# First loads of k and q issued by two queues, the first chunk in two tiles, tau's load behind them

### What is the reference?

```python
def _attn_ref(q, k, v, tau):                      # q, k, v: 1 x 6016 x 256
    qn = q / (np.linalg.norm(q, axis=1, keepdims=True) + 1e-06)
    kn = k / (np.linalg.norm(k, axis=1, keepdims=True) + 1e-06)
    s = kn.transpose(0, 2, 1) @ qn / tau
    s = s - s.max(-1, keepdims=True)
    a = np.exp(s)
    a /= a.sum(-1, keepdims=True) + 1e-09
    return (v @ a)
...
h = x @ w_in; x = np.maximum(0.01 * h, h) @ w_out             # 256 -> 2048 -> 256
x = (sigmoid(x @ w_gate) * (x @ w_val)) @ w_out2              # 256 -> 1536 -> 256
```

### What does the change do?

SyncE no longer loads tau first. It loads the first chunk as two loads of one tile (256 KB), each with a semaphore of its own, then chunks 2 and 4, and then tau. ScalarE's queue issues the loads of chunks 1, 3 and 5 before ScalarE's first work. TensorE starts on the first tile when that tile is there, and ScalarE squares the first chunk when both are. All later loads remain as they were.

```diff
+            def load_first_chunk():
+
+                for t, loaded in enumerate((kq_in[0], kq_first)):
+                    sp.dma_start(kq[:, 0, t:t + 1, :], kq_in_dram[:, bass.ds(t, 1), :]).then_inc(loaded, 16)
...
-            sp.dma_start(tau_c[:, 0:1], tau.partition_broadcast(P)).then_inc(tau_in, 16)
...
-            for slot in range(KQ_SLOTS):
+            load_first_chunk()
+            for slot in range(2, KQ_SLOTS, 2):
                 load_chunk(0, slot)
+
+            sp.dma_start(tau_c[:, 0:1], tau.partition_broadcast(P)).then_inc(tau_in, 16)
...
         def _(act):
+            for slot in range(1, KQ_SLOTS, 2):
+                act.dma_start(kq[:, slot, :, :],
+                              kq_in_dram[:, bass.ds(slot * CHUNK, CHUNK), :]).then_inc(kq_in[slot], 16)
...
                 act.wait_ge(kq_in[slot], 16 * (r + 1))
+                if c == 0:
+                    act.wait_ge(kq_first, 16)
...
                 for t in range(n):
+                    if first and t > 0 and not split:
+                        pe.wait_ge(kq_first, 16)
```

More of the change, by code:

```diff
@@ L186, in build @@
         gv_in = [sem(f"gv_in{n}") for n in range(2)]
+        kq_first = sem("kq_first")
         kq_in = [sem(f"kq_in{n}") for n in range(KQ_SLOTS)]
```

### What does the profiler show before the change?

One profiled execution on the slowest core, in us unless ns is written; L12 is line 12 of the kernel. 1 busy time (PEld: TensorE's weight loads), 2 busy tenths in 40 slices (PEclk: granted clock), 3 DMA queues, 4 the chain that ended last, 5 costly groups with the idle time before them and its releaser, 6 DMA issues.

```text
span 1083.2 us, 13878 instructions
## 1 busy us (share of the span) xinstructions
PE 1076.2 (99%) x4888; PEld 904.1 (83%) x4888; DVE 819.2 (76%) x1251; ACT 578.6 (53%) x995; POOL 162.4 (15%) x166
## 2 busy tenths in 40 slices
PE   9999999999999999999999999999999999999998
PEld 8978878888888888887888888888888888899898
DVE  6898789986678776568787567877667877766877
ACT  7886665555454445454545455444555444545443
POOL 6441225510002210002120000221000111000000
PEclk9999999999999999999999999999999999999999
DMA  8724633444234333243433423333422343422430
GB/s 321 281 79 170 238 127 131 166 174 138 103 107 141 132 132 113 101 141 102 136 104 104 138 102 136 112 132 103 141 102 103 136 136 105 142 102 100 143 130 34
DMA packets 30437, 144.55 MB, mean 133 GB/s; under 512 B 3232, under 2 KB 4256, under 8 KB 30368
## 3 DMA queue, kind: packets, MB, share of 16 engines
q1 hardware_dynamic: 30368, 143.67, 38.1%
HBM read 119.14 MB, written 24.51 MB: 133 GB/s over the span
## 4 chain that ended last, share of the span: by engine, by line
PE 95%; DVE 2%; ACT 1%; issue 1%; DMA 0%; SPq 0%; DVEq 0%; ACTq 0%
PE ps L1130 31%; PE ps L1134 30%; PE ps L1131 30%; PE ps L1158 2%; PE ps L1154 0%; PE ps L1153 0%; PE ps L1155 0%; PE ps L1138 0%; DVE u L878 0%; DMA kq<-in_kq_dram 0%; DVE ring L948 0%; DVE u L872 0%; DVE gp L913 0%; ACT blocks L605 0%; ACT yx L561 0%
## 5 line engine op out<-in xcount | busy, mean ns | idle before, releaser
L1130 PE MATMUL ps<-yx,ring 128*128 128x512 f32 (+1 forms) x504 | 195.6, 388 | 0.5 <-DVE u L878 0.2
L1134 PE MATMUL ps<-yx,ring 128*128 128x512 f32 (+1 forms) x504 | 194.5, 386 | 0.7 <-DVE yx L863 0.7
L1131 PE MATMUL ps<-yx,ring 128*128 128x512 f32 (+1 forms) x504 | 194.2, 385 | 0.0
L913 DVE TENSOR_TENSOR gp<-blocks,gp 128x512 fp32r<-128x512 f32 (+1 forms) x192 | 130.4, 680 | 74.1 <-ACT blocks L605 72.6
L623 ACT ACTIVATE gp<-second 128x512 fp32r<-128x512 f32 (+1 forms) x144 | 89.2, 624 | 176.0 <-DVE second L925 175.2
L599 ACT ACTIVATE gp<-blocks 128x512 fp32r<-128x512 f32 (+1 forms) x144 | 89.1, 619 | 131.7 <-DVE blocks L884 107.0
L1134 PE MATMUL ps<-gp,wo_hi 128*128 128x512 f32 (+1 forms) x384 | 147.9, 385 | 0.0
L1130 PE MATMUL ps<-gp,wo_hi 128*128 128x512 f32 (+1 forms) x384 | 147.9, 385 | 0.0
L1131 PE MATMUL ps<-gp,wo_lo 128*128 128x512 f32 (+1 forms) x384 | 147.8, 385 | 0.0
L872 DVE TENSOR_TENSOR u<-ps,s 128x512 f32<-128x512 f32 (+1 forms) x120 | 81.4, 678 | 83.4 <-PE ps L1134 83.2
L1130 PE MATMUL ps<-vx,ring 128*128 128x512 f32 (+1 forms) x336 | 130.0, 387 | 0.6 <-DVE u L878 0.6
(11 more groups left out here) (130 smaller groups left out, 1751.3 us busy)
## 6 DMA issues: line engine op xcount, KB each, us to landing
ring<-weight_slots SPq DMA_DIRECT2D x100, 896.0 KB, 4.6
weight_slots<-ring SPq DMA_DIRECT2D x20, 896.0 KB, 4.7
kq<-in_kq_dram SPq DMA_DIRECT2D x23, 512.0 KB, 5.3
v_raw<-in_v_dram SPq DMA_DIRECT2D x10, 512.0 KB, 4.7
out_dram<-second SPq DMA_DIRECT2D x5, 1024.0 KB, 9.0
piece<-in_w_out_dram SPq DMA_DIRECT2D x14, 256.0 KB, 3.4
w_in_raw<-in_w_in_dram SPq DMA_DIRECT2D x2, 1024.0 KB, 10.4
raw_gate<-in_w_gv_dram SPq DMA_DIRECT2D x6, 256.0 KB, 4.4
```

The source lines that it names most:

```text
L913: nc.vector.tensor_tensor(g_block(group, b, 1), block_tile(group, b), g_block(group, b, 0).bitcast(F32), ALU.subtract).then_inc(g_split, 1)
L1130: nc.tensor.matmul(acc, w_h, x_h, start=start, stop=False, skip_group_check=more)
L1131: nc.tensor.matmul(acc, w_l, x_h, start=False, stop=False, skip_group_check=more)
L1134: return nc.tensor.matmul(acc, w_h, x_l, start=False, stop=stop, skip_group_check=more)
```

### How fast was the old version?

| | |
|---|---|
| time, median of 3 runs | 1084.77 us (1084.54 to 1085.45) |
| time of the profiled execution | 1084.94 us |
| span of the profiled execution | 1083.2 us |
| TensorE (PE) busy | 1076.2 us, 99% |
| VectorE (DVE) busy | 819.2 us, 76% |
| ScalarE (ACT) busy | 578.6 us, 53% |
| GpSimd (POOL) busy | 162.4 us, 15% |
| chunk loads | 23 of 512.0 KB, median 5.3 us from issue to landing |
| chain that ended last | PE 95%, DVE 2%, ACT 1%, issue 1%, DMA 0% |

### Did it help?

Change in run time: +0.15%.

Over 17 runs each, the changed kernel takes 1086.60 us (median, 1086.23 to 1087.60) and the kernel before 1084.96 us (1084.15 to 1085.99). The ratio is 1.0015, 95% interval [1.0008, 1.0022]: slower by 1.6 us. The profiled execution took 1087.22 us with a span of 1085.4 us, 2.2 us longer than the span before; it is the second slowest of the 17, so its profile shows rather more of a loss than the median.

A forecast was written before the change was run, and what follows sets the result against it. The prediction took TensorE to bound the kernel almost from the first microsecond: 1084.77 less 0.5 for the earlier start and a third of 1.5 for the clock, given as 1083.9 us, range 1082.4 to 1085.0 us.

The forecast's parts named there:

- TensorE bounds the kernel almost from the first microsecond: Whole kernel: after the first chunk's load the chain stays on TensorE, so everything later shifts with TensorE; no separate size.
- Taken away: 1.0 us, of which at most 0.5 counts: Head: 0.44 us of issue and 0.6 us of first-chunk transfer saved; warming products until 4.59 us cap the gain.
- Chunk 3 takes bandwidth from chunk 2: First loads: chunk 3 on the second queue slows chunk 2, which TensorE wants some 3.2 us after its start.
- the strongest way to a slower time: First loads: two queues share transfers, chunk 2 comes 1 us too late for TensorE, and the kernel takes 1085.3 us.
- A slow stretch that could end sooner: TensorE's first 16 records, 0.40 us each against 0.22 later: without preceding idle time, up to 1.5 us may go; one in three.

### Why was the prediction wrong?

The forecast was 1083.9 us, range 1082.4 to 1085.0, as the likeliest case 0.9 us faster. Measured were 1086.60 us, 1.6 us slower (ratio 1.0015). It stayed within 0.2%, to which the forecast gave 0.85, but on the other side. The sum is also a little off: 1084.77 less 0.5 and less a third of 1.5 is 1083.8, not 1083.9.

**The main cause.** ScalarE begins its first work 2.91 us later (first square at 7.99 instead of 5.08 us), and the first TensorE product that needs its work, on the halves into which ScalarE and GpSimd split chunk 1, has only about 0.9 us to spare (0.05 us in a second profile of the unchanged kernel). Two delays add up in series. The first chunk's second tile lands at 6.6 us instead of the whole chunk at 5.1. Then comes ScalarE's table load, 1.28 us, which had run at 0.73 us in the shadow of the transfers and now stands behind the wait, because the change gave the first square a second semaphore. The square carries one of its two waits; the other is an instruction of its own of 17 ns, which stands ahead of the table load (6.64 and 6.69 us). So the copy of chunk 1 begins at 8.95 instead of 6.63 us, GpSimd is through with its half of the split at 12.58 instead of 10.27, and TensorE begins at 12.64 instead of 11.18. From there it works nearly without a pause, and the 1.46 us stay. About 0.7 us more come at the end of the stage, where the last sum of squares begins at 44.99 instead of 42.80 us: TensorE waits 0.34 us for it and starts the first product on it at 46.27 instead of 44.40 us, and the short products behind that fall back another 0.3 us. Together this is the 2.18 us by which the long part of the kernel, the products with the weights from 72 us on, starts later; the rest of the span is 1011.3 us in both profiles.

With the table load alone put back ahead of the wait, and both queues kept, the kernel took 1085.34 us beside 1085.08 for before (ratio 1.0005, interval [0.9997, 1.0014]), and the long part started at 71.91 us beside 71.90. The late tile alone is thus absorbed, at least in the profile: it uses up the slack, with GpSimd through at 11.22 us. What overran it was the table load on top. In the unchanged kernel, a table load made late in the same way and an idle square behind it, 2.4 us of delay with whole chunks on one queue, put the long part 1.35 us later and the time 1.0 us up.

**"TensorE bounds the kernel almost from the first microsecond": wrong as a reason.** This is the step that failed: the forecast moved only the start of TensorE, let everything later shift with it, and gave ScalarE and GpSimd no term. The chain of waits ran through TensorE before, but it names only the last to arrive. At 11.18 us GpSimd's result had been there for 0.9 us, and only because TensorE was at its slow pace. The slack of the engines next to the chain was never asked for. ScalarE and GpSimd were a second chain, 0.9 us behind the first, and the change touched their start.

**"Taken away: 1.0 us, of which at most 0.5 counts": the amount was not reached, and would have been worth nothing.** The first tile was expected near 4.0 us; it landed at 5.04. With all loads in the same order on one queue, and so without chunk 1 beside it, it landed in time for TensorE to start at 4.39 us, 0.7 us earlier than before, and the kernel took 1086.73 us with the late table load and 1085.86 without. In these runs TensorE's start on chunk 0 did not set the end; the split of chunk 1 did.

**"Chunk 3 takes bandwidth from chunk 2": chunk 2 was late, without effect on the end.** TensorE waited 1.43 us for chunk 2, more than the 1 us named as the strongest way to a slower time. But with the table load put ahead it still waited 1.25 us for chunk 2, and the loss was gone. That chunk 3 made it late is not shown: with all loads on one queue, chunk 1 ahead of it and chunk 3 behind it, TensorE still began chunk 2 at 9.15 and 9.39 us, against 9.23 in the changed kernel.

**"A slow stretch that could end sooner" (one in three, up to 1.5 us): it did end sooner, for nothing.** TensorE's records of four-byte products changed from 0.43 to about 0.22 us each near 6.6 us in the changed kernel and near 10.6 us before. TensorE then stood and waited instead of working slowly. The reason given, no idle time ahead of it, does not fit: 0.45 us of idle time preceded it in the changed kernel. Nor does the 1.00 that the forecast read as the granted clock of the slow stretch say much: the trace's record of the clock begins only at 10.62 us, at 1.00, where the pace doubles, and before that the view prints 1.00 for want of a record. A pace of half suggests the lower of the clock's two levels (1.2 and 2.4 GHz), but no record states it.

**What no step held: the extra wait in ScalarE's first square.** It was in the diff and was read as a matter of synchronisation alone. The table load is one line in the profile at 0.73 us, on no chain and with no cost there, and nothing in the source says where it stands. The Trainium skill, "ScalarE: Activation LUTs", section "Step-by-step: what each stage is for", says that the compiler places the load right before the activation that needs it; the order in the traces agrees: the load is the last instruction ahead of that activation, and so behind the wait that has become an instruction of its own.

**What stays open.** The interval with the table load early, [0.9997, 1.0014], overlaps that of the changed kernel, [1.0008, 1.0022]; nine of its twelve times are under the fastest of the changed kernel's 17 (1086.23 us), and the traces tell the two apart. Against the second profile of the unchanged kernel, whose long part starts at 71.61 us, it is 0.3 us late, so the late tile may cost that much. The kernel before with only the table load late took 1.0 us more ([1.0002, 1.0019]), which its one profile does not show in the first 72 us. With one queue in the new order the timed loss, 1.65 us, is larger than the 0.47 us that its profile shows there.

### What carries over to other kernels?

When a change adds a wait to the first instruction of an engine that needs a set-up, look where the set-up ends up: one small activation ahead of the wait for data keeps ScalarE's table load in the shadow of the first transfers (2.14 instead of 6.69 us here). Before crediting an earlier start of the busiest engine, ask of each engine that feeds it how long its results had lain ready: here that was 0.9 us, and a delay of 2.9 us on the feeder ate it and more, while starts 0.4 to 0.7 us earlier on TensorE brought nothing. When two queues loaded what the stage needs first, the first piece came later than alone (the first chunk's second tile at 6.6 us with two queues, 4.3 us with one), and the next piece earlier (chunk 1 by 7.6 us against 7.9): look at the order of landing, not at the number of queues.

### What did the runs show of the hardware?

Three orders of the first loads moved different amounts in the first microseconds. The busy time by stretch has, in the last three columns, granted clock, DMA share and GB/s. Before, with tau first and whole chunks on one queue:

```profile
2.00:3.00 1.00, 1.00 (x6) 1.00 (x6) 0.00 (x0) 0.01 (x1) 0.00 (x0) 1.00 0.62 54
3.00:4.00 1.00, 1.00 (x7) 1.00 (x7) 0.00 (x0) 0.00 (x0) 0.00 (x0) 1.00 0.76 262
...
5.00:6.00 1.00, 0.90 (x2) 0.81 (x3) 0.00 (x0) 0.92 (x1) 0.00 (x0) 1.00 1.01 389
```

The changed kernel, with two queues:

```profile
2.00:3.00 1.00, 1.00 (x6) 1.00 (x6) 0.00 (x0) 0.00 (x0) 0.00 (x0) 1.00 0.66 176
3.00:4.00 1.00, 1.00 (x7) 1.00 (x7) 0.00 (x0) 0.00 (x0) 0.00 (x0) 1.00 1.03 412
...
5.00:6.00 1.00, 0.96 (x2) 0.84 (x3) 0.00 (x0) 0.00 (x0) 0.00 (x0) 1.00 1.06 426
```

The changed kernel's loads on one queue: the first chunk in two tiles, then chunks 1 to 5, then tau:

```profile
2.00:3.00 1.00, 1.00 (x6) 1.00 (x6) 0.00 (x0) 0.00 (x0) 0.00 (x0) 1.00 0.93 291
3.00:4.00 1.00, 1.00 (x7) 1.00 (x7) 0.00 (x0) 0.00 (x0) 0.00 (x0) 1.00 0.89 279
...
5.00:6.00 1.00, 1.00 (x4) 0.82 (x3) 0.00 (x0) 0.99 (x2) 0.00 (x0) 1.00 0.93 229
```

With tau's 0.5 KB in front, little moved before 3 us (54 GB/s); without it 176 and 291 GB/s did. The first chunk's load is also issued 0.44 us later behind tau's, and no run moves tau alone, so tau's share in this is not shown. On one queue in the new order the rate then fell to 229 GB/s, with the DMA engines 0.93 busy, and chunk 1 landed 1.4 us later than before; no run here shows why. In the changed kernel, with two queues, it stayed above 400 from 3 to 9 us. The Trainium skill, "DMA: Bandwidth & Descriptors", section "Issuing engines are not separate DMA queues", says that loads from several engines run on the same DMA engines and only save issue time; between 4 and 9 us the old order on one queue moved 389 to 418 GB/s in each microsecond and the changed kernel 401 to 434, so the trace agrees roughly; the slow new order on one queue is not explained by it.

TensorE's pace at the start is not a property of the kernel. Its records of four-byte products went over to the fast pace near 10.6 and 9.3 us in the two profiles of the kernel before, and were fast from the first, at 5.2 us, in the two that differ from it only on ScalarE, where eight records took 1.99 us right behind an idle time of 0.6 us. In all eight traces the record of the granted clock begins, at 1.00, where the pace rises or shortly ahead of it: at 10.62 and 9.29 us in the kernel before, 4.98 and 4.70 in the two with ScalarE late, 6.59 in the changed kernel, 7.30 in it with the table load early, 6.99 and 5.28 with its loads on one queue. Ahead of that the 1.00 in the rows stands for no record. Near the end, two profiles have a stretch at a slightly slower pace, with the granted clock on record at 1.00. The same group of products, 1011 to 1060 us, in the kernel before and then in the one with the table load alone late (mean ns last but one):

```profile
L1130 PE MATMUL ps<-yx,ring 128*128 128x448 f32 x52 | 19.1, 366 | 0.0
```

```profile
L1132 PE MATMUL ps<-yx,ring 128*128 128x448 f32 x50 | 18.4, 369 | 0.0
```

By the starts of the records it is 206.7 ns apiece against 202.9, 2%, which made 0.9 us between 1001 and 1063 us. The second profile of the unchanged kernel lost 1.4 us between 894 and 999 us. A single profile of this kernel can thus be 1 us longer for a reason that has nothing to do with its edit, and for a change at the head, the head of the trace is the better witness.
